# Two-phase second MLP: seven products for both of its layers, and a one-step Mish gate

**Trace summary.** One profiled execution on the slowest core, in us unless ns is written; L12 is line 12 of the kernel. 1 busy time (PEld: TensorE's weight loads), 2 busy tenths in 40 slices (PEclk: granted clock), 3 DMA queues, 4 the chain that ended last, 5 costly groups with the idle time before them and its releaser, 6 DMA issues.

```text
span 808.2 us, 12677 instructions
## 1 busy us (share of the span) xinstructions
PE 800.6 (99%) x4988; PEld 712.7 (88%) x4988; DVE 498.5 (62%) x721; ACT 385.2 (48%) x603; POOL 148.1 (18%) x211
## 2 busy tenths in 40 slices
PE   7999999999999999999999999999999999999998
PEld 6999999988888888888889989989988998998996
DVE  6866665655445545335646777767666566766664
ACT  4544433433334333433435566565555456556553
POOL 2432244403340431304420101210000000000000
PEclk9999999999999999999999999999999999999999
DMA  7653365434342443327664363478433258424202
GB/s 261 215 166 110 112 207 199 147 107 160 124 166 79 138 136 118 118 91 261 243 222 160 125 251 133 166 269 360 169 136 138 91 216 331 169 97 178 92 0 79
DMA packets 42619, 132.17 MB, mean 164 GB/s; under 512 B 7104, under 2 KB 11968, under 8 KB 42560
## 3 DMA queue, kind: packets, MB, share of 16 engines
q1 hardware_dynamic: 30288, 84.17, 29.3%
q0 software_dynamic: 12128, 46.93, 16.8%
q10 hardware_dynamic: 144, 0.26, 0.1%
HBM read 91.49 MB, written 35.91 MB: 158 GB/s over the span
## 4 chain that ended last, share of the span: by engine, by line
PE 98%; DVE 1%; DMA 0%; ACT 0%; issue 0%; DVEq 0%
PE psum L1158 8%; PE psum L1157 8%; PE psum L1301 8%; PE psum L1302 8%; PE psum L1156 8%; PE psum L1300 8%; PE psum L1143 8%; PE psum L1144 8%; PE psum L1145 8%; PE psum L1280 7%; PE psum L1278 7%; PE psum L1279 7%; PE psum L1100 1%; PE psum L1066 1%; PE psum L1132 1%; PE psum L1133 1%
## 5 line engine op out<-in xcount | busy, mean ns | idle before, releaser
L828 DVE TENSOR_TENSOR pool_words<-psum,pool_words 128x512 f32<-128x512 f32 (+1 forms) x80 | 50.6, 632 | 112.7 <-ACT pool_words L580 112.7
L1158 PE MATMUL psum<-g_hi,w_lo 128*128 128x512 f32 (+1 forms) x320 | 117.5, 367 | 0.0
L1157 PE MATMUL psum<-g_lo,w_hi 128*128 128x512 f32 (+1 forms) x320 | 117.5, 367 | 0.0
L1156 PE MATMUL psum<-g_hi,w_hi 128*128 128x512 f32 (+1 forms) x320 | 117.5, 367 | 0.0
L1143 PE MATMUL psum<-x_hi,w_hi 128*128 128x512 f32 (+1 forms) x300 | 111.9, 373 | 0.0
L1145 PE MATMUL psum<-x_hi,w_lo 128*128 128x512 f32 (+1 forms) x300 | 110.2, 367 | 0.0
L1144 PE MATMUL psum<-x_lo,w_hi 128*128 128x512 f32 (+1 forms) x300 | 110.2, 367 | 0.0
L580 ACT ACTIVATE pool_words<-psum 128x512 f32<-128x512 f32 (+1 forms) x80 | 44.3, 553 | 134.3 <-PE psum L1145 126.4
L1280 PE MATMUL psum<-w_hi,w_lo 128*128 128x384 f32 x288 | 96.5, 335 | 0.0
L1278 PE MATMUL psum<-w_hi 128*128 128x384 f32 x288 | 96.5, 335 | 0.0
L1279 PE MATMUL psum<-w_lo,w_hi 128*128 128x384 f32 x288 | 96.4, 335 | 0.0
(11 more groups left out here) (122 smaller groups left out, 1508.6 us busy)
## 6 DMA issues: line engine op xcount, KB each, us to landing
w_hi<-s_hi SPq DMA_DIRECT2D x24, 896.0 KB, 5.0
w_lo<-s_lo SPq DMA_DIRECT2D x24, 896.0 KB, 7.0
w_hi<-t_hi SPq DMA_DIRECT2D x18, 384.0 KB, 5.5
w_lo<-t_lo SPq DMA_DIRECT2D x18, 384.0 KB, 6.6
pool_words<-w_out POOLq DMA_DIRECT2D x26, 256.0 KB, 4.1
pool_words<-qT SPq DMA_DIRECT2D x18, 256.0 KB, 4.2
pool_words<-v SPq DMA_DIRECT2D x18, 256.0 KB, 4.4
pool_words<-w POOLq DMA_DIRECT2D x18, 256.0 KB, 3.7
```

Of the source, the lines that this page charges most:

```text
L1156: pe.matmul(ps, w_hi[:, 1, cols], g_hi[:, s, here], start=f == 0, stop=False)
L1157: pe.matmul(ps, w_hi[:, 1, cols], g_lo[:, s, here], start=False, stop=False)
L1158: mm = pe.matmul(ps, w_lo[:, 1, cols], g_hi[:, s, here], start=False, stop=f == FT - 1)
```

**Old kernel.**

| quantity | value |
|---|---|
| median of three runs | 810.87 us (810.82 to 811.56) |
| profiled execution | 810.03 us, span 808.2 us |
| TensorE busy | 800.6 us, 99%; granted clock full throughout |
| VectorE, ScalarE, GpSimd busy | 62%, 48%, 18% |
| TensorE's waits after 450 us | none listed |
| VectorE subtraction, 128x768 | 0.95 us each |
| ScalarE copy, SBUF 128x512 / 128x768 | 0.62 / 0.84 us each |
| ScalarE copy, PSUM 128x384 | 0.49 us each |
| GpSimd's issue of one store | 0.55 us |
| DMA, busiest slices after 450 us | 413 to 416 GB/s |
| chain that ended last | TensorE 98%, VectorE 1% |
| last matmul begins, span ends | 804.68 us, 808.2 us |

**Task.**

```python
def _moe_ref(x, w_in, w_out):
    h = x @ w_in
    g = h - np.tanh(h)
    return g @ w_out

def _moe2_ref(x, w_in, w_out):
    h = x @ w_in
    sp = np.where(h > 20.0, h, np.log1p(np.exp(np.minimum(h, 20.0))))
    g = h * np.tanh(sp)
    return g @ w_out
```

**Patch.** Each super of the second MLP is worked in two phases: first the first layer of all eight pairs, then the output layer, which is now also seven products instead of eight, in 28 units of 12 matmuls with 384 columns. The gated hidden blocks of a super all stay in SBUF; VectorE makes their sums (t1 to t4) there, ScalarE and VectorE split each operand into its parts. The gate is one ScalarE activation (Mish) in place of minimum, exponential, polynomial, logarithm, exponential and two products. The operands of w_out are now the ones that are made once, stored and loaded again (in halves of 512 KB, high and low); those of w_in are made anew for every super: raw block loaded, summed by GpSimd (`add_in`), split by ScalarE and VectorE (`in_hi`, `in_lo`). The last seven steps of token blocks (`step_hi`, `step_lo`, `store_step`) are made in the first super's first phase; there GpSimd stores a step, then adds the next token block, then adds the next pair's weights. The inputs and the output are laid out by blocks in DRAM.

```diff
+OUT_ORDER = (M1, M5, M2, M7, M3, M6, M4)
+OUT_BANKS = {M1: 0, M6: 0, M2: 2, M7: 4, M4: 4, M5: 6, M3: 6}
+OUT_STARTS, OUT_STOPS = (M1, M5, M2, M7), (M2, M3, M6, M4)
+QUADS = PAIRS // 2
+UNITS = 7 * QUADS
+HALVES = 14
...
-LATE_STEP_AT = {2 + _i: EARLY_STEPS + _i for _i in range(7)}
-
-LATE_SPLIT_AT = {2 + _i: FT - LAST_LAG - 1 + _i for _i in range(LAST_LAG + 1)}
+
+STEP_PLACE = [0 if k >= EARLY_STEPS + 4 else k % 2 for k in range(len(STEPS))]
+
+
+def stored_before(k, place):
+    return 32 * STEP_PLACE[:k].count(place)
...
+        def product_ps(n, i):
+            return bank[(4 if n % 2 else 6) + (0 if i in IN_FIRST_BANK else 1)][:, 0:HALF_TOKENS]
+
+        def out_ps(i):
+            return psum[:, OUT_BANKS[i]:OUT_BANKS[i] + 2, 0:HALF_TOKENS]
...
+            def add_in(n):
+                pool.wait_ge(in_lo_done, 3 * n + 1)
+                add_blocks(raw_in(n), in_sums, 4 * n)
...
                 pool.wait_ge(step_lo_done, k + 1)
                 if what == "weights" and i == 0:
-                    add_weights(n)
-                if what == "tokens" and i + 1 < len(TOKEN_STEPS):
+                    add_blocks(raw[n % 2], weight_sums, 4 * n)
+                if what == "tokens" and i + 1 < len(TOKEN_STEPS) and k < EARLY_STEPS:
                     add_tokens(n, i + 1)
-                pool.dma_start(to_hi, o_hi[k % 2][:, 0:step_words(k)].bitcast(f32)).then_inc(step_stored[k % 2], 16)
-                pool.dma_start(to_lo, o_lo[k % 2][:, 0:step_words(k)].bitcast(f32)).then_inc(step_stored[k % 2], 16)
+                pool.dma_start(to_hi, hi).then_inc(step_stored[place], 16)
+                pool.dma_start(to_lo, lo).then_inc(step_stored[place], 16)
+                if what == "tokens" and i + 1 < len(TOKEN_STEPS) and k >= EARLY_STEPS:
+                    add_tokens(n, i + 1)
...
+            for s in range(SUPERS):
+                for j in range(PAIRS):
+                    if s == 0 and j >= 2:
+                        store_step(EARLY_STEPS + j - 2)
+                    if 2 <= j + 1 < PAIRS:
+                        add_in(PAIRS * s + j + 1)
+                if s == 0:
+                    store_step(EARLY_STEPS + 6)
+                if s + 1 < SUPERS:
+                    add_in(PAIRS * (s + 1))
+                    add_in(PAIRS * (s + 1) + 1)
 
...
+            def load_half(s, h):
+
+                if h >= 4:
+                    sp.wait_ge(unit_used, 2 * (UNITS * s + 2 * (h - 4) + 2))
+                elif h >= 2:
+                    sp.wait_ge(product_ready, 7 * (PAIRS * s + 6))
+                elif s == 0:
+                    sp.wait_ge(y_step, FT * GROUPS)
+                else:
+                    sp.wait_ge(unit_used, 2 * (UNITS * (s - 1) + 2 * (HALVES - 2 + h) + 2))
+                b, words = WEIGHT_OF[OUT_ORDER[h // 2]], PAIRS * BLOCK // 2
+                at, r = h % 2 * words, half_at(h)
+                for place in range(2):
+                    sp.wait_ge(step_stored[place], stored_before(max(LAST_WEIGHT_STEP.values()) + 1, place))
+                sp.dma_start(w_hi[:, 1, r * words:(r + 1) * words].bitcast(f32), s_hi[b, :, at:at + words]).then_inc(half_loaded[r], 16)
+                sp.dma_start(w_lo[:, 1, r * words:(r + 1) * words].bitcast(f32), s_lo[b, :, at:at + words]).then_inc(half_loaded[r], 16)
...
+            def gate(n, i):
+                act.wait_ge(sums_taken, 4 * n + 3 + i)
+                words = home(i, n % PAIRS // 2)[:, :, n % 2 * HALF_TOKENS:(n % 2 + 1) * HALF_TOKENS]
+                act.activation(words, words, ACT.Mish).then_inc(gate_done, 1)
 
             def unit_hi(u):
+                s, k, q = u // UNITS, u % UNITS // QUADS, u % QUADS
+                if k in (0, 2, 4):
+                    act.wait_ge(gate_done, 2 * (PAIRS * s + 2 * q + 1) + (1 if k == 0 else 2))
+                elif k == 1:
+                    act.wait_ge(t1_done, PAIRS * s + 2 * q + 2)
+                else:
+                    act.wait_ge(t_done, 12 * s + {3: QUADS, 5: 0, 6: 2 * QUADS}[k] + q + 1)
                 if u >= G_UNITS:
-                    act.wait_ge(y2_triple, OUT_TILES * (u - G_UNITS + 1))
+                act.activation(unit_words(g_hi, x_hi, u), out_operand(k, q), ACT.Copy).then_inc(unit_hi_done, 1)
...
-            def u_exp(u):
-                act.wait_ge(min_done, u + 1)
-                act.activation(work_a[u % 2], work_a[u % 2], ACT.Exp).then_inc(u_done, 1)
-
-            def inverse(u):
-                act.wait_ge(n_done, u + 1)
-                act.activation(work_a[u % 2], work_b[u % 2], ACT.Ln, bias=2.0).then_inc(ln_done, 1)
-                act.wait_ge(ln_done, u + 1)
-                act.activation(work_a[u % 2], work_a[u % 2], ACT.Exp, scale=-1.0).then_inc(inv_done, 1)
...
+            act.preload_act_table_set("mish")
+            keep_y(GROUPS - 1)
+            for s in range(SUPERS):
+                for j in range(PAIRS):
+                    n = PAIRS * s + j
+                    keep_part(n, M1)
+                    if j == PAIRS - 1:
+                        unit_hi(UNITS * s)
+                    elif j > 0:
+                        gate(n - 1, 0)
+                    keep_part(n, M6)
+                    keep_part(n, M5)
+                    if s == 0 and j > 0:
+                        step_hi(EARLY_STEPS + j - 1)
+                    if 2 <= j + 1 < PAIRS:
+                        in_hi(n + 1, 1)
+                        in_hi(n + 1, 2)
+                    if j == PAIRS - 1:
+                        gate(n - 1, 0)
+                        unit_hi(UNITS * s + 1)
+                    if j > 0:
+                        gate(n - 1, 1)
+                    if j + 2 < PAIRS:
+                        in_hi(n + 2, 0)
+                more, after = s + 1 < SUPERS, PAIRS * (s + 1)
+                gate(after - 1, 0)
+                gate(after - 1, 1)
+                for at in range(2, UNITS):
+                    unit_hi(UNITS * s + at)
+                    if more and at == 3:
+                        in_hi(after, 0)
+                    if at == 5:
+                        keep_out_part(s, M1, first_sum)
+                    if more and at == 7:
+                        in_hi(after, 1)
+                        in_hi(after, 2)
+                    if at == 9:
+                        keep_out_part(s, M5, second_sum)
+                    if more and at == 19:
+                        in_hi(after + 1, 0)
+                    if at == 21:
+                        keep_out_part(s, M3, third_sum)
+                    if more and at == 23:
+                        in_hi(after + 1, 1)
+                        in_hi(after + 1, 2)
+                    if at == 25:
+                        keep_out_part(s, M6, first_sum)
...
+            def t2(s, q):
+
+                dve.wait_ge(unit_lo_done, UNITS * s + QUADS + q + 1)
+                dve.wait_ge(gate_done, 2 * (PAIRS * s + 2 * q + 2))
+                b12, b22 = home(0, q)[:, 1, :], home(1, q)[:, 1, :]
+                dve.tensor_tensor(b12, b22, b12, ALU.subtract).then_inc(t_done, 1)
+
+            def t3(s, q):
+                dve.wait_ge(t_done, 12 * s + q + 1)
+                b11, b12 = (home(0, q)[:, j, :] for j in range(2))
+                dve.tensor_tensor(b11, b12, b11, ALU.subtract).then_inc(t_done, 1)
+
+            def t4(s, q):
+                dve.wait_ge(unit_lo_done, UNITS * s + 2 * QUADS + q + 1)
+                b12, b21 = home(0, q)[:, 1, :], home(1, q)[:, 0, :]
+                dve.tensor_tensor(b21, b21, b12, ALU.subtract).then_inc(t_done, 1)
...
+            keep_y(GROUPS - 1)
+            for s in range(SUPERS):
+                for j in range(PAIRS):
+                    n = PAIRS * s + j
+                    if 2 <= j + 1 < PAIRS:
+                        in_lo(n + 1, 0)
+                    take_sum(n, M2)
+                    if j == PAIRS - 1:
+                        unit_lo(UNITS * s)
+                    elif j > 0:
+                        t1(n - 1)
+                    take_sum(n, M7)
+                    if 2 <= j + 1 < PAIRS:
+                        in_lo(n + 1, 1)
+                    if j == PAIRS - 1:
+                        t1(n - 1)
+                    take_sum(n, M3)
+                    if 2 <= j + 1 < PAIRS:
+                        in_lo(n + 1, 2)
+                    if j == PAIRS - 1:
+                        unit_lo(UNITS * s + 1)
+                    keep_c21(n)
+                    if s == 0 and j > 0:
+                        step_lo(EARLY_STEPS + j - 1)
+                more, after = s + 1 < SUPERS, PAIRS * (s + 1)
+                for at in range(2, UNITS):
+                    unit_lo(UNITS * s + at)
+                    if at == 2:
+                        t1(after - 1)
+                    if more and at == 3:
+                        in_lo(after, 0)
+                    if at // QUADS == 1:
+                        t2(s, at % QUADS)
+                    if more and at == 7:
+                        in_lo(after, 1)
```

(118 more changed lines are left out.)

568 lines of the change are left out of this document (218 added, 350 removed).

**Forecast.** TensorE was taken to bound the kernel, never waiting in the second MLP: 810.9 - 21.6 (matmuls) + 11 (ring) + 2 (output phases) = 802.3 us, lowered to 801 for unseen slack, range 791 to 809.

**After the run.** Run time went down by 0.54%.

| | before | after |
|---|---|---|
| median | 811.01 us (810.82 to 811.56, 4 runs) | 806.66 us (805.72 to 807.77, 4 runs) |
| span of the profiled execution | 808.2 us | 804.5 us |
| TensorE busy | 800.6 us | 785.7 us |

The ratio is 0.9946, 95% interval 0.9929 to 0.9963: faster by 4.35 us. The forecast was 801 us, range 791 to 809. The time lies in the range; the gain is 4.35 us where 9.9 us was forecast.

The account below looks back on a forecast made before the run.

Parts of the forecast that it names:

- The matmul time: Second MLP: 864 matmuls (196.8 us) give way to 1,008 of 384 columns (175.2 us), 21.6 us less if nothing waits.
- The gate was said to give nothing: Second MLP: the gate's saving is on engines that were not waited for and gives nothing.
- The output phases: Output phases: VectorE just keeps up, given 1 us; half and token loads run ahead, 1 us more.
- A ring through GpSimd in the first phase: First super's first phase: 10.4 us with token add, 8.2 without, against the pair's 7.3; 11 us in all.
- the sum itself: Whole kernel: 810.9 - 21.6 + 11 + 2 = 802.3 us.
- some slack that I have not seen: Whole kernel: unseen slack is likelier than more stalls, so 801 us in place of the summed 802.3.

Follow-up runs that it names:

- the kernel with the third place: The change, with the sixth of the seven late token steps written to a third buffer in SBUF: 799.57 us (ratio 0.9866).
- the one with the new order: The change, with GpSimd adding the next weights before storing and adding tokens, and ScalarE and VectorE making steps earlier in the pair: 796.82 us (0.9831).
- the one with the later loads: The change, with the first super's third and fourth half of w_out's operands loaded after all eight pairs' products: 801.84 us (0.9898).

**Why the gain was forecast in sign, and at twice its size.**

The main cause of the outcome: TensorE bounded the second MLP and never waited there, the change took 22.1 us of matmuls from it, and 18.6 us came back as time lost, 16.4 of it in the first layer of the first super (74.7 us for eight pairs that take 58.3 without a wait). 8.5 us of these were one wait for a store: with nothing changed but the buffer of one step, so that this wait is gone, the kernel took 799.57 us and not 806.66 (7.1 us less and not 8.5, since its fourth pair lost 2.1 us more than in the change, mostly to the lower clock).

- The matmul time was forecast as 21.6 us less. Right: 22.1 us, from 371.9 us of matmuls before and six phases of 58.3 us after.
- The gate was said to give nothing. Right: the kernel before with nothing changed but its gate, one Mish activation in place of seven operations, took 810.52 us against 810.67. It is room on ScalarE and VectorE that the new phases use. How they would run with the old gate wasn't tried.
- The output phases were given 2 us for VectorE and loads together. Right in size: they lost 1.3, 0.8 and 0 us. How that divides between the two wasn't tested.
- A ring through GpSimd in the first phase (store of a step of token blocks, token add, adds of the next weights, splits, next step) was said to take 10.4 us with a token add and 8.2 without, against the pair's 7.3, and to cost 11 us: three times 3.1 and twice 0.9. The ring was there, its size was too large: from store to store it took 9.56, 9.56 and 9.76 us with the add and 7.79 without, and the first seven pairs lost 7.9 us. GpSimd's token add took 1.85 us, not 2.2. With the four token adds left out, the pairs of 9.2 to 9.7 us fell to 7.9, and the kernel took 801.26 us.
- The step that failed is the sum itself: it ended with the five pairs of the ring and had no term for the last pair, which lost 8.5 us. The last three of the seven late steps share one buffer, so the sixth may only be written when the store of the fifth has landed; the diff said so (`STEP_PLACE`). That store took 9.31 us, since 2.1 MB of operand loads were issued with it; with those loads issued later it took 3.44 us. TensorE stood still for 5.5 us and then ran at the lower of its clock's levels (granted clock 0.50) for 5.9 us, which cost 2.8 us more. With a third buffer for the sixth step alone the last pair took 7.28 us in place of 15.76.
- From a sum of 802.3 us the forecast then went down to 801, since "some slack that I have not seen is likelier than more stalls". That was a guess without a row, and it went the wrong way. The ring, put 3.1 us too high, hid a part of the missing 8.5 us; that the total is no further off is luck.
- The forecast also had no term for the hold-up of one engine by another: GpSimd's adds hold up VectorE's subtractions between SBUF tiles. A GpSimd subtraction on unused words, that nobody waits for, made pairs of 7.28 us into 7.83, while GpSimd stood idle for 3.0 us a pair behind it. How much of the ring's 7.9 us is this, and how much the order of the queues, isn't parted: a kernel with GpSimd's weight adds ahead of the store, and the steps made earlier, won 3.3 us of the 7.9, but its token adds moved too, one pair ahead, and the long pairs (8.3 to 8.8 us) moved with them.

Taken apart, the first super's phase of 74.7 us goes down to 63.3 with a third buffer and the other order of the queues, 61.5 with GpSimd's token adds cut in halves as well, and 61.0 with none of them, against 58.3. The last 2.7 us lie in six pairs (7.64 to 7.76 us each) in which a step's low part took 1.32 to 1.45 us on VectorE beside a weight add of GpSimd; in the last pair, without weight adds, it took 0.96 us and the pair 7.31. That points to the same hold-up, but no run left the weight adds out. The version with the third buffer, the other order and the adds in halves computes everything and takes 792.49 us, 0.9778 of the kernel before and about 14 us less than the change.

**What to carry to other kernels.**

When a change takes matmuls away from a TensorE that never waits, the gain is that time less the longest ring through the helper engines, so write each ring out to its end, with every buffer that has to be free again and the landing time of its store under the loads that are issued with it. Count an operation of GpSimd between SBUF tiles as work of VectorE too where VectorE's operands are both in SBUF, and cut it into pieces if it can't go. A wait of TensorE can cost more than its length: behind the 5.35 us here the matmuls ran at half rate for 5.9 us.

**What the runs showed of the hardware.**

- VectorE against GpSimd: a 128x512 subtraction between SBUF tiles took 0.69 us alone, 2.54 us beside a GpSimd subtraction of 1.86 us, 1.71 us beside one of 1.03 us. VectorE's operations with a PSUM operand stayed at 0.55 us. It isn't bound to one pair of instructions: with the token adds done by VectorE, three of the four took 1.41 us beside GpSimd's weight adds, and the fourth 0.95 us alone.
- TensorE's clock: after 5.35 us of idle time it was at the lower level (matmuls of 384 columns 0.32 us apart, not 0.174) for 5.9 us. Shorter waits went both ways. It fell behind 1.51 us in the kernel with the third place and behind 1.84 us in the one with the new order; it stayed full behind 1.45 us in the change, behind 1.48 us in the kernel with the third place, and behind 2.00 us in the one with the later loads.
- A store of 384 KB landed after 9.3 us beside 2.1 MB of loads, and after 3.2 to 3.4 us without them.
- The Mish activation of 128x768 took 0.83 us, as long as a copy of that size (0.84 us).
